# Attention and two feed-forward layers on one core: full-row key bits, reciprocals by transposes, key masks out of PSUM, small operations on ScalarE, values in two groups

## The chip, the cores and the metric

One core of a Trainium2 chip runs the whole program. Its engines work from queues of their own and meet at semaphores: TensorE (PE; its weight loads PEld), VectorE (DVE), ScalarE (ACT), GpSimd (POOL) and SyncE (SP), which issues the DMAs. The metric is the time of one execution on the device in microseconds; the median of 3 runs of the kernel before is 1600.83 us (1600.69 to 1601.49).

## The reference

```python
B, H, S, D = 2, 8, 768, 64                          # q, k, v: [B, H, S, D]; proj: [64, 6]
q_bits = (q @ proj > 0); k_bits = (k @ proj > 0)
mask = bucket(q_bits)[:, None] == bucket(k_bits)[None, :]      # all six bits the same
scores = where(mask, q @ k.T / sqrt(D), -1e9)
attn = exp(scores - max(scores)); attn = attn / (sum(attn) + 1e-9)
x = heads side by side of (attn @ v)                # [1536, 512]
h = x @ w_in;  x = (h * tanh(softplus(h))) @ w_out  # 512 -> 2048 -> 512
P = softmax-like gate of x, 8 rounds of row and column scaling
out = sum over 8 experts of P[:, e] * (relu(x @ w1[e]) @ w2[e])
```

## The kernel before, in words

Attention comes first and takes the first 272 us; the two feed-forward layers follow and keep TensorE in one queue to the end. Products that need more than the fast float32 format holds are made from a high and a low part of each operand.

Attention goes head by head: 16 heads, in 8 pairs. A step is one tile of 128 query rows of one head; a pair has 12 steps (s), its two heads taking turns. A chunk is six steps (i), three row tiles of both heads; there are 16 chunks (c), two to a pair. For each step TensorE makes scores of 128 by 768 into one of two wide PSUM buffers (`scores`, lines 266 and 267: a product of the heads and a product of the mask rows that adds a large number where the buckets differ). VectorE clamps them into `prob` with the row's extreme beside it (`clamp`, 380), ScalarE takes exponentials with the row sums (`exponentials`, 484), TensorE transposes the six 128 by 128 blocks in two halves (`turn`, 299), ScalarE moves the left half to `p_turned` (`move_left`, 493) and VectorE the right (`move_right`, 409). Scores run two steps ahead of the transposes. The right half of a step's transposes waits until VectorE has copied that of the step before, and scores wait until their buffer's last user but one is through (`items_used`).

When a chunk's six steps are through, TensorE multiplies its transposed rows with the values in three groups (`values`, 314), in steps 1, 3 and 5 of the next chunk: each matmul uses 64 columns of the array, one half for each head. The reciprocals of the row sums are made by VectorE (`invert`, 414, 417, 421: add epsilon, reciprocal, spread each to 64 columns), turned by TensorE in step 3 with three float32 matmuls against the identity (`reciprocals`, 327), moved by ScalarE (`move_recips`, 508), and multiplied in by VectorE at step 0 of the chunk after (`normalise`, 433).

The mask rows of a pair are prepared in the pair before. In step s = 6 TensorE makes the query bits, in step s = 7 the key bits (`bits`, 289): eight matmuls of 384 columns each into one of the two score buffers, in turn with the scores (`bits_item`, `score_item`). For the query every matmul has 128 rows; for the key the high part has 128 rows and the low part 64 (`pk_st[0:D]` with `k_mask[0:D]`, whose upper half holds the mask rows). VectorE turns the query bits to 0, 1 or -1 in bfloat16 (`compare`, 387) and ScalarE scales them (501); for the key VectorE compares (387), which frees the buffer, and then makes the two heads' mask rows from the result in SBUF (401). GpSimd splits the heads of the next pair meanwhile (lines 219 to 226, through the helper at 44), makes the low part of x (231), and at the end of attention splits the first weight slices (244, 246). SyncE's queue brings heads, values and weights.

The order on every engine is written out by hand in a function `step(n)` for each; no planner is involved. At the start the projection is split on GpSimd (203 to 209), TensorE waits for it (349), and VectorE makes the low parts of the first two heads.

Of the kernel before, what the change touches and what calls it, by code (L numbers as in the profile page):

```python
# [15 lines left out]
ALU = mybir.AluOpType  # L16
# [6 lines left out]
P = 128  # L23
# [23 lines left out]
def attention(nc, ctx, shared, q_t, k_t, v_p, proj_rows, mask_consts, slices):  # L47
# [35 lines left out]
    shared.prob_at = nc.sbuf_base  # L83
    prob = sb("prob", [P, 4, S])
    q_bits = sb("q_bits", [P, S], BF16)
    k_bits = sb("k_bits", [P, S], BF16)
    p_raw = sb("p_raw", [P, 2, P])
    assert nc.sbuf_base - shared.prob_at == 32 * NC

    shared.turned_at = nc.sbuf_base  # L90
    p_turned = sb("p_turned", [P, 2, 2, QT, HS])
    v_sb = sb("v_sb", [P, 4, QT, D])
    pq_hi = sb("pq_hi", [P, 2, P], F32R)
    pq_lo = sb("pq_lo", [P, 2, P], F32R)
    pk_st = sb("pk_st", [P, 2, P], F32R)
    consts = sb("mask_rows", [P, 6])
    one = sb("one", [P, 1])
    neg_max = sb("neg_max", [P, 4])
# [9 lines left out]
    consts_loaded = sem("consts_loaded")  # L108
    first_loaded = [sem(f"first_loaded{i}") for i in range(4)]
    proj_ready = sem("proj_ready")  # L110
    head_parts = sem("head_parts")
    q_copied = [sem(f"q_copied{i}") for i in range(4)]
    first_highs = sem("first_highs")
# [82 lines left out]
    def gpsimd(pool):  # L196
        pool.memset(one[:, :], 1.0).then_inc(proj_ready, 1)
        pool.memset(ident[:, :], 0.0).then_inc(proj_ready, 1)
        pool.wait_ge(proj_ready, 2)
        pool.affine_select(out=ident[:, :], in_=ident[:, :], compare_op=ALU.not_equal, fill=1.0,  # L200
                           base=0, pattern=[[-1, P]], channel_multiplier=1).then_inc(proj_ready, 1)
        pool.wait_ge(consts_loaded, 32)
        round_high(pool, pq_hi[:, :, :], p_raw[:, :, :], one[:, :]).then_inc(proj_ready, 1)
        round_high(pool, pk_st[:, :, :], p_raw[:, :, :], one[:, :]).then_inc(proj_ready, 1)
        pool.wait_ge(proj_ready, 5)
        pool.tensor_tensor(pq_lo[:, :, :], p_raw[:, :, :], as_f32(pq_hi[:, :, :]), ALU.subtract)\
            .then_inc(proj_ready, 1)
        pool.wait_ge(proj_ready, 6)
        pool.tensor_tensor(pk_st[D:P, :, :], p_raw[D:P, :, :], as_f32(pk_st[D:P, :, :]), ALU.subtract)\
            .then_inc(proj_ready, 1)  # L210

        def split(h):
            slot, raw = h % 4, h % 2
            pool.wait_ge(heads_loaded[raw], 32 * (h // 2))
            if h >= 4:

                pool.wait_ge(items_used, pair_scored(h // 2 - 2))
            q_low, k_low = q_st[D:P, slot, :], k_mask[0:D, slot, :]
            round_high(pool, q_st[:, slot, :], q_raw[:, raw, :], one[:, :]).then_inc(head_parts, 1)
            pool.wait_ge(head_parts, 4 * h + 1)  # L220
            pool.tensor_tensor(q_low, q_raw[D:P, raw, :], as_f32(q_low), ALU.subtract).then_inc(head_parts, 1)
            pool.wait_ge(head_parts, 4 * h + 2)
            round_high(pool, k_hi[:, slot, :], k_raw[:, raw, :], one[:, :]).then_inc(head_parts, 1)
            pool.wait_ge(head_parts, 4 * h + 3)
            pool.tensor_tensor(k_low, k_raw[0:D, raw, :], as_f32(k_hi[0:D, slot, :]), ALU.subtract)\
                .then_inc(head_parts, 1)
            pool.wait_ge(head_parts, 4 * h + 4)

        def x_low(pair):
            pool.wait_ge(x_hi_ready, pair + 1)  # L230
            pool.tensor_tensor(x_slice(x_lo, pair), o_norm[:, :], as_f32(x_slice(x_hi, pair)),
                               ALU.subtract).then_inc(x_lo_ready, 1)

        pool.wait_ge(proj_ready, 7)
        for pair in range(1, PAIRS):
            if pair >= 3:
                x_low(pair - 3)
            split(2 * pair)
            split(2 * pair + 1)
        x_low(PAIRS - 3)  # L240

        for u in range(4):
            pool.wait_ge(first_slices[u], 16)
            round_high(pool, w_hi[u], w_raw[:, u, :], one[:, :]).then_inc(slice_highs, 1)
            pool.wait_ge(slice_highs, u + 1)
            pool.tensor_tensor(w_lo[u], w_raw[:, u, :], as_f32(w_hi[u]), ALU.subtract)\
                .then_inc(shared.slice_lo, 1)
        x_low(PAIRS - 2)

    def tensor(pe):  # L250
        def scores(m):
            pair, t, side = place(m)
            slot, item = (2 * pair + side) % 4, score_item(m)
            if t == 0:
# [2 lines left out]
                if h >= 2:  # L257
                    pe.wait_ge(q_copied[h % 4], 16 * ((h - 2) // 4 + 1))
                pe.wait_ge(q_masked, h + 1)
                pe.wait_ge(k_masked, h + 1)  # L260
            pe.wait_ge(items_used, item - 1)
            q_cols = slice(t * P, (t + 1) * P)
            for c in range(2):
# [6 lines left out]
        def bits(pair, side):  # L270
# [8 lines left out]
            for c in range(2):  # L279
                cols = slice(c * HS, (c + 1) * HS)  # L280
                parts = []
                for j in range(2):
                    slot = (2 * pair + j) % 4
                    if side == 0:
                        parts += [(pq_hi[:, j, :], q_st[:, slot, cols]), (pq_lo[:, j, :], q_st[:, slot, cols])]
                    else:
                        parts += [(pk_st[:, j, :], k_hi[:, slot, cols]), (pk_st[0:D, j, :], k_mask[0:D, slot, cols])]
                for i, (w, x) in enumerate(parts):
                    last = pe.matmul(score_ps[item % 2][:, c, 0:HS], w, x, start=(i == 0), stop=(i == 3))  # L289
            last.then_inc(items_ready, 1)  # L290
# [12 lines left out]
        def values(c, part):  # L303
            pair = c // 2
            if part == 0:
# [3 lines left out]
                if c >= 1:  # L309

                    pe.wait_ge(recips_moved, c)
            for kt in (2 * part, 2 * part + 1):
                for side in range(2):
                    last = pe.matmul(out_ps[c % 2][D * side:D * side + D, 0:HS],  # L314
                                     v_sb[:, (2 * pair + side) % 4, kt, :], p_turned[:, c % 2, side, kt, :],
                                     start=(kt == 0), stop=(kt == QT - 1))
            if part == 2:
                last.then_inc(out_ready if c < CHUNKS - 1 else shared.values_done, 1)

        def reciprocals(c):  # L320
# [3 lines left out]
                pe.wait_ge(normed, c)  # L324
            for t in range(3):
                rows = inv_wide[:, t, :, :].rearrange("p j d -> p (j d)")
                last = pe.matmul(out_ps[(c + 1) % 2][:, t * P:(t + 1) * P], rows, ident[:, :],  # L327
                                 start=True, stop=True)
            last.then_inc(recips_ready, 1)

        def step(n):
            pair, s = divmod(n, PS)
            w, i = divmod(n, CS)
            if n + 2 < STEPS:
                scores(n + 2)
            if w >= 1 and i in (1, 3, 5):
                values(w - 1, i // 2)
            turn(n)
            if w >= 1 and i == 3:
                reciprocals(w - 1)  # L340
# [7 lines left out]
            pe.transpose(turn_ps[0][:, 0:P], ident[:, :], ident[:, :])  # L348
        pe.wait_ge(proj_ready, 7)
        bits(0, 0)  # L350
        bits(0, 1)
        scores(0)
        scores(1)
# [6 lines left out]
        hidden_tile(pe, shared, shared.hid[0], 0, 0)  # L360
        values(CHUNKS - 1, 0)
        values(CHUNKS - 1, 1)
        values(CHUNKS - 1, 2)
        reciprocals(CHUNKS - 1)
        pe.wait_ge(shared.slice_lo, 2)
        hidden_tile(pe, shared, shared.hid[1], 1, 0)
# [6 lines left out]
    def vector(dve, meanwhile):  # L373
# [7 lines left out]
                              score_ps[item % 2][:, :, 0:HS], -SCALE, -MASKED, ALU.mult, ALU.min,  # L381
                              accum_out=neg_max[:, slot:slot + 1]).then_inc(items_used, 1)

        def compare(bits, item, offset):

            dve.wait_ge(items_ready, item + 1)
            dve.tensor_scalar(bits[D:P, :].rearrange("p (c k) -> p c k", c=2),
                              score_ps[item % 2][D:P, :, 0:HS], 0.0, consts[D:P, offset:offset + 1],
                              ALU.is_gt, ALU.subtract).then_inc(items_used, 1)

        def query_bits(pair):
            if pair >= 1:
                dve.wait_ge(q_masked, 2 * pair)
            compare(q_bits, bits_item(pair, 0), 0)

        def key_bits(pair):
            item = bits_item(pair, 1)
            compare(k_bits, item, 1)
            dve.wait_ge(items_used, item + 1)
            for j in range(2):  # L400
                dve.tensor_scalar(k_mask[D:P, (2 * pair + j) % 4, :], k_bits[D:P, :], consts[D:P, 4 + j:5 + j],
                                  None, ALU.mult).then_inc(k_masked, 1)

        def move_right(n):
            c, t, side = n // CS, (n % CS) // 2, n % 2
# [4 lines left out]
                            turn_ps[1][:, 0:HS].rearrange("p (t q) -> p t q", t=3)).then_inc(right_moved, 1)  # L410

        def invert(c):
            dve.wait_ge(exps_ready, CS * (c + 1))
            dve.tensor_scalar(sum_eps[:, :], row_sum[:, c % 2, :, :].rearrange("p t j -> p (t j)"), EPS, None,
                              ALU.add).then_inc(eps_added, 1)
            dve.wait_ge(eps_added, c + 1)
            dve.reciprocal(inv_sum[:, :], sum_eps[:, :]).then_inc(inv_ready, 1)
            dve.wait_ge(inv_ready, c + 1)
            if c >= 1:
                dve.wait_ge(recips_ready, c)  # L420
            dve.tensor_copy(inv_wide[:, :, :, :].rearrange("p t j d -> p (t j) d"),
                            inv_sum[:, :].unsqueeze(2).to_broadcast([P, 6, D])).then_inc(inv_spread, 1)

        def normalise(c):
            cols = slice((c % 2) * HS, (c % 2 + 1) * HS)
# [10 lines left out]
        def step(n):  # L436
# [4 lines left out]
            if w >= 2 and i == 0:  # L441
                normalise(w - 2)
            move_right(n)
            if w >= 1 and i == 1:
                invert(w - 1)
            if s == 6 and pair + 1 < PAIRS:
                query_bits(pair + 1)
            if s == 7 and pair + 1 < PAIRS:
                key_bits(pair + 1)

        dve.memset(shared.ones[:, :], 1.0).then_inc(shared.ones_ready, 1)
        for h in range(2):
            dve.wait_ge(first_highs, h + 1)
# [23 lines left out]
    def scalar(act, meanwhile):  # L477
# [19 lines left out]
        def query_mask(pair):  # L497

            act.wait_ge(items_used, bits_item(pair, 0) + 1)
            for j in range(2):  # L500
                act.mul(q_mask[D:P, (2 * pair + j) % 4, :], q_bits[D:P, :], consts[D:P, 2 + j:3 + j])\
                   .then_inc(q_masked, 1)

        def move_recips(c):
            act.wait_ge(recips_ready, c + 1)
# [8 lines left out]
        def step(n):  # L514
            pair, s = divmod(n, PS)
            w, i = divmod(n, CS)
            move_left(n)
            if n + 2 < STEPS:
                exponentials(n + 2)
            if n + 3 == STEPS:  # L520
# [15 lines left out]
            act.activation(q_mask[0:D, h, :], q_raw[0:D, h, :], ACT.Copy).then_inc(head_parts, 4)  # L536
        act.wait_ge(consts_loaded, 32)
        query_mask(0)
        for m in range(2):
            exponentials(m)  # L540
        for n in range(STEPS):
            step(n)
        meanwhile()
        move_recips(CHUNKS - 1)
        for half in range(2):
# [654 lines left out]
```

## Time and profile before

| | |
|---|---|
| median of 3 runs | 1600.83 us (1600.69 to 1601.49) |
| the profiled execution | 1598.84 us, its span 1597.1 us |
| mean granted TensorE clock | 0.995 |
| busy share of the span | PE 99%, PEld 80%, DVE 29%, ACT 29%, POOL 24% |
| attention / the rest | until 272 us / from 272 us |

The page gives shares over the whole span, of which attention is a sixth; in attention VectorE and ScalarE are far busier than their 29%. A busy TensorE is not one at its peak: the records of successive matmuls overlap, and a matmul's start can wait inside what looks like busy time. The distance between the starts of successive groups tells what a group takes. A float32 matmul leaves two records, a transpose or a matmul in the fast format one; some records are missing.

### The profile page before, as it was taken

To read this page: it belongs to the slowest core of one execution; us is meant where nothing else is said; L and a number is where in the kernel's file an instruction comes from. 1 tells how busy PE (TensorE), PEld (TensorE's weight loads), DVE (VectorE), ACT (ScalarE), POOL (GpSimd) and SP (SyncE) were. 2 spreads that over 40 slices of the span, in tenths; PEclk is the share of its full clock that TensorE was granted. 3 is DMA by queue.
4 is the path that set the end of the run, shared out by engine and by line. 5 is a ranking of instruction groups with operands and counts; after the bars stand their busy time and mean duration, and the time that the engine had idled before them with its cause. 6 is when DMAs were issued, how large, how long until landed. Compare 5 with 4: busy or idle time off the path is not lost.

```text
span 1597.1 us, 17867 instructions
## 1 busy us (share of the span) xinstructions
PE 1579.0 (99%) x7409; PEld 1277.6 (80%) x7409; DVE 461.5 (29%) x813; ACT 459.4 (29%) x750; POOL 386.6 (24%) x192
## 2 busy tenths in 40 slices
PE   8999999999999999999999999999999999999999
PEld 6676666888888878888888888888888888888887
DVE  6777775112111233112112112111111121121121
ACT  5666656434444310211121121130121122112110
POOL 4454353444444300310220130040021012004000
PEclk8999999999999999999999999999999999999999
DMA  4222221322322200210120020020011012001000
GB/s 152 65 85 81 69 73 53 125 93 93 105 93 94 91 0 1 66 40 0 40 67 0 14 93 0 1 79 27 0 64 42 0 38 68 0 13 41 27 27 27
DMA packets 26400, 81.89 MB, mean 51 GB/s; under 512 B 3152, under 2 KB 5328, under 8 KB 26320
## 3 DMA queue, kind: packets, MB, share of 16 engines
q1 hardware_dynamic: 26320, 80.76, 15.4%
q8 instruction: 59, 0.97, 0.3%
q14 instruction: 21, 0.17, 0.0%
HBM read 74.85 MB, written 3.15 MB: 49 GB/s over the span
## 4 chain that ended last, share of the span: by engine, by line
PE 96%; DVE 2%; issue 1%; ACT 0%; DMA 0%; POOL 0%; SPq 0%; DVEq 0%
PE wide_ps L564 14%; PE wide_ps L565 14%; PE wide_ps L566 14%; PE ps L785 11%; PE ps L787 11%; PE ps L786 11%; PE ps L299 4%; PE ps L314 4%; PE ps L716 3%; PE ps L717 3%; PE ps L718 3%; PE wide_ps L289 2%; PE wide_ps L266 2%; PE wide_ps L267 2%; PE ps L327 1%
## 5 line engine op out<-in xcount | busy, mean ns | idle before, releaser
L864 ACT ACTIVATE g_hi<-wide_ps 128x512 fp32r<-128x512 f32 x192 | 114.8, 598 | 870.7 <-PE wide_ps L566 870.7
L963 DVE SCALAR_TENSOR_TENSOR g_lo<-wide_ps,g_hi 128x512 fp32r<-128x512 f32 x192 | 132.7, 691 | 778.9 <-ACT g_hi L864 778.9
L677 POOL TENSOR_TENSOR w_lo_early<-staged,w_hi_early 128x1024 fp32r<-128x1024 f32 x52 | 124.4, 2392 | 772.0 <-ACT w_hi_early L833 772.0
L564 PE MATMUL wide_ps<-x_hi,w_hi_early 128*128 128x512 f32 x480 | 187.1, 390 | 0.0
L564 PE MATMUL wide_ps<-x_hi,w_hi_late 128*128 128x512 f32 x480 | 186.8, 389 | 0.0
L566 PE MATMUL wide_ps<-x_hi,w_lo_early 128*128 128x512 f32 x480 | 186.8, 389 | 0.0
L565 PE MATMUL wide_ps<-x_lo,w_hi_early 128*128 128x512 f32 x480 | 186.8, 389 | 0.0
L566 PE MATMUL wide_ps<-x_hi,w_lo_late 128*128 128x512 f32 x480 | 186.8, 389 | 0.0
L565 PE MATMUL wide_ps<-x_lo,w_hi_late 128*128 128x512 f32 x480 | 186.7, 389 | 0.0
L677 POOL TENSOR_TENSOR w_lo_late<-staged,w_hi_late 128x1024 fp32r<-128x1024 f32 x56 | 133.8, 2394 | 172.6 <-ACT w_hi_late L833 172.6
L785 PE MATMUL ps<-w_hi_late,g_hi 128*128 128x512 f32 x384 | 149.9, 390 | 0.0
L785 PE MATMUL ps<-w_hi_early,g_hi 128*128 128x512 f32 x384 | 149.7, 390 | 0.0
L787 PE MATMUL ps<-w_lo_late,g_hi 128*128 128x512 f32 x384 | 149.5, 389 | 0.0
L786 PE MATMUL ps<-w_hi_late,g_lo 128*128 128x512 f32 x384 | 149.4, 389 | 0.0
L787 PE MATMUL ps<-w_lo_early,g_hi 128*128 128x512 f32 x384 | 149.4, 389 | 0.0
L786 PE MATMUL ps<-w_hi_early,g_lo 128*128 128x512 f32 x384 | 149.4, 389 | 0.0
L566 PEld LDWEIGHTS wide_ps<-x_hi,w_lo_early 128*128 128x128 f32 x480 | 90.1, 188 | 18.8
L564 PEld LDWEIGHTS wide_ps<-x_hi,w_hi_late 128*128 128x128 f32 x480 | 90.2, 188 | 18.7
L566 PEld LDWEIGHTS wide_ps<-x_hi,w_lo_late 128*128 128x128 f32 x480 | 90.1, 188 | 18.8
L564 PEld LDWEIGHTS wide_ps<-x_hi,w_hi_early 128*128 128x128 f32 x480 | 90.1, 188 | 18.6
L565 PEld LDWEIGHTS wide_ps<-x_lo,w_hi_early 128*128 128x128 f32 x480 | 90.1, 188 | 18.6
L565 PEld LDWEIGHTS wide_ps<-x_lo,w_hi_late 128*128 128x128 f32 x480 | 90.1, 188 | 18.6
(122 smaller groups left out, 2204.5 us busy)
## 6 DMA issues: line engine op xcount, KB each, us to landing
staged<-slices SPq DMA_DIRECT2D x108, 512.0 KB, 3.5
q_raw<-q_t SPq DMA_DIRECT2D x16, 384.0 KB, 3.0
k_raw<-k_t SPq DMA_DIRECT2D x16, 384.0 KB, 4.2
v_sb<-v_p SPq DMA_DIRECT2D x16, 192.0 KB, 2.5
out<-out_sb SPq DMA_DIRECT2D x12, 256.0 KB, 2.0
q_mask<-q_st SPq DMA_DIRECT2D x14, 192.0 KB, 3.1
w_raw<-slices SPq DMA_DIRECT2D x4, 512.0 KB, 7.6
gate_raw<-w_gate SPq DMA_DIRECT2D x1, 256.0 KB, 3.1
```

What stands on the lines that cost most here:

```text
L299: last = pe.transpose(turn_ps[half][:, kt * P:(kt + 1) * P], prob[:, n % 4, cols], ident[:, :])
L314: last = pe.matmul(out_ps[c % 2][D * side:D * side + D, 0:HS], v_sb[:, (2 * pair + side) % 4, kt, :], p_turned[:, c % 2, side, kt, :], sta ...
L564: pe.matmul(dst, w_hi[:, cols], shared.x_hi[:, c, xs], start=(c == 0), stop=False)
L565: pe.matmul(dst, w_hi[:, cols], shared.x_lo[:, c, xs], start=False, stop=False)
L566: last = pe.matmul(dst, w_lo[:, cols], shared.x_hi[:, c, xs], start=False, stop=(c == 3))
L677: pool.tensor_tensor(w_lo[u % 8], staged[:, u % 4, :], as_f32(w_hi[u % 8]), ALU.subtract)\
L716: pe.matmul(acc[i][:, :], w_hi[slot][:, cols], g_hi[:, g, :], start=(s == 0), stop=False)
L785: pe.matmul(acc[i][:, :], g_hi[:, g, rows], w_hi[slot][:, cols], start=(j == 0), stop=False)
L786: pe.matmul(acc[i][:, :], g_lo[:, g, rows], w_hi[slot][:, cols], start=False, stop=False)
L787: last = pe.matmul(acc[i][:, :], g_hi[:, g, rows], w_lo[slot][:, cols], start=False, stop=(j == M2 - 1))
L864: act.activation(g_hi[:, j % 4, :], hid[j % 2][:, :], ACT.Relu).then_inc(expert_hi, 1)
L963: dve.scalar_tensor_tensor(out=g_lo[:, j % 4, :], in0=hid[j % 2][:, :], scalar=0.0, in1=as_f32(g_hi[:, j % 4, :]), op0=ALU.max, op1=ALU.su ...
```

## The change

Key bits: a new operand `pk_top` holds the rounded projection in its upper 64 rows and zeros in its lower, so that the low part too is a product over 128 rows; the lower rows of `k_mask` are cleared at the start. VectorE then writes the two heads' mask rows by two compares straight from PSUM, the first of which tells that the key masks come and the second frees the buffer; the bfloat16 key bits and the two scalings from SBUF are gone. The query bits are compared with another operator, and ScalarE's scale for them takes other columns of the constants. Reciprocals: the three float32 matmuls against the identity become transposes; the addition of epsilon and the spreading go from VectorE to ScalarE, the reciprocal stays on VectorE one step earlier. Values: two groups of three key tiles, in steps 1 and 4, in place of three groups of two.

```diff
+    pk_top = sb("pk_top", [P, 2, P], F32R)
+    eps_col = sb("eps_col", [P, 1])
...
+        round_high(pool, pk_top[0:D, :, :], p_raw[0:D, :, :], one[0:D, :]).then_inc(proj_ready, 1)
...
-        pool.wait_ge(proj_ready, 7)
+        pool.wait_ge(proj_ready, 8)
...
-                pe.wait_ge(k_masked, h + 1)
+                pe.wait_ge(k_masked, pair + 1)
+                pe.wait_ge(items_used, bits_item(pair, 1) + 1)
...
-                        parts += [(pk_st[:, j, :], k_hi[:, slot, cols]), (pk_st[0:D, j, :], k_mask[0:D, slot, cols])]
+                        parts += [(pk_st[:, j, :], k_hi[:, slot, cols]), (pk_top[:, j, :], k_mask[:, slot, cols])]
...
-            for kt in (2 * part, 2 * part + 1):
+            for kt in range(3 * part, 3 * part + 3):
...
-                last = pe.matmul(out_ps[(c + 1) % 2][:, t * P:(t + 1) * P], rows, ident[:, :],
-                                 start=True, stop=True)
+                last = pe.transpose(out_ps[(c + 1) % 2][:, t * P:(t + 1) * P], rows, ident[:, :])
...
-            if w >= 1 and i in (1, 3, 5):
-                values(w - 1, i // 2)
+            if w >= 1 and i in (1, 4):
+                values(w - 1, i // 3)
...
         bits(0, 0)
+        pe.wait_ge(proj_ready, 8)
+        pe.wait_ge(cleared, 2)
         bits(0, 1)
...
         def key_bits(pair):
             item = bits_item(pair, 1)
-            compare(k_bits, item, 1)
-            dve.wait_ge(items_used, item + 1)
-            for j in range(2):
-                dve.tensor_scalar(k_mask[D:P, (2 * pair + j) % 4, :], k_bits[D:P, :], consts[D:P, 4 + j:5 + j],
-                                  None, ALU.mult).then_inc(k_masked, 1)
+            compare(k_mask[D:P, 2 * pair % 4, :], item, ALU.subtract, 1).then_inc(k_masked, 1)
+            compare(k_mask[D:P, 2 * pair % 4 + 1, :], item, ALU.subtract, 1).then_inc(items_used, 1)
...
         def invert(c):
-            dve.wait_ge(exps_ready, CS * (c + 1))
-            dve.tensor_scalar(sum_eps[:, :], row_sum[:, c % 2, :, :].rearrange("p t j -> p (t j)"), EPS, None,
-                              ALU.add).then_inc(eps_added, 1)
             dve.wait_ge(eps_added, c + 1)
+            if c >= 1:
+                dve.wait_ge(inv_spread, c)
             dve.reciprocal(inv_sum[:, :], sum_eps[:, :]).then_inc(inv_ready, 1)
-            dve.wait_ge(inv_ready, c + 1)
-            if c >= 1:
-                dve.wait_ge(recips_ready, c)
-            dve.tensor_copy(inv_wide[:, :, :, :].rearrange("p t j d -> p (t j) d"),
-                            inv_sum[:, :].unsqueeze(2).to_broadcast([P, 6, D])).then_inc(inv_spread, 1)
...
-            if w >= 1 and i == 1:
+            if w >= 1 and i == 0:
                 invert(w - 1)
...
+        dve.memset(as_f32(k_mask[D:P, :, :]), 0.0).then_inc(cleared, 1)
+        dve.memset(as_f32(pk_top[D:P, :, :]), 0.0).then_inc(cleared, 1)
...
+        def add_eps(c):
+            if c >= 1:
+                act.wait_ge(inv_ready, c)
+            act.wait_ge(exps_ready, CS * (c + 1))
+            act.activation(sum_eps[:, :], row_sum[:, c % 2, :, :].rearrange("p t j -> p (t j)"), ACT.Identity,
+                           bias=eps_col[:, 0:1]).then_inc(eps_added, 1)
+
+        def spread(c):
+            act.wait_ge(inv_ready, c + 1)
+            if c >= 1:
+                act.wait_ge(recips_ready, c)
+            act.activation(inv_wide[:, :, :, :].rearrange("p t j d -> p (t j) d"),
+                           inv_sum[:, :].unsqueeze(2).to_broadcast([P, 6, D]), ACT.Copy).then_inc(inv_spread, 1)
...
+            if w >= 1 and i == 0:
+                add_eps(w - 1)
             move_left(n)
+            if w >= 1 and i == 1:
+                spread(w - 1)
             if n + 2 < STEPS:
                 exponentials(n + 2)
```

## Rows read from the trace of the kernel before

**Rows 1.** The page: busy time by engine, and the chain of waits by engine.
```profile
PE 1579.0 (99%) x7409; PEld 1277.6 (80%) x7409; DVE 461.5 (29%) x813; ACT 459.4 (29%) x750; POOL 386.6 (24%) x192
...
PE 96%; DVE 2%; issue 1%; ACT 0%; DMA 0%; POOL 0%; SPq 0%; DVEq 0%
```
**Rows 2.** Timeline of PE, 90 to 108 us: start, duration, engine, line, operation.
```profile
91.45 0.42 PE L266 MATMUL wide_ps<-k_hi,q_st 128*128 128x384 f32 x1
...
92.32 1.51 PE L314 MATMUL ps<-p_turned,v_sb 128*64 128x384 f32 x8
93.77 0.88 PE L299 MATMUL ps<-ident,prob 128*128 128x128 f32 x6
94.40 0.42 PE L266 MATMUL wide_ps<-k_hi,q_st 128*128 128x384 f32 x1
...
95.18 0.82 PE L299 MATMUL ps<-ident,prob 128*128 128x128 f32 x6
95.75 0.42 PE L289 MATMUL wide_ps<-q_st,pq_hi 128*128 128x384 f32 x1
...
97.25 0.33 PE L266 MATMUL wide_ps<-k_hi,q_st 128*128 128x384 f32 x1
...
100.11 0.42 PE L289 MATMUL wide_ps<-k_hi,pk_st 128*128 128x384 f32 x1
...
103.06 0.45 PE L266 MATMUL wide_ps<-k_hi,q_st 128*128 128x384 f32 x1
```
**Rows 3.** Timeline of PE, one reciprocal group and the last values block.
```profile
75.26 0.83 PE L327 MATMUL ps<-ident,inv_wide 128*128 128x128 f32 x6
...
275.25 4.09 PE L314 MATMUL ps<-p_turned,v_sb 128*64 128x384 f32 x24
```
**Rows 4.** Line 421 (ns min/median/max), and the transposes behind its long execution.
```profile
L421 DVE COPY inv_wide<-inv_sum x16: 359/360/1475, 37.0 to 273.5; 128x384 f32<-128x384 f32 x16
...
88.11 0.55 PE L299 MATMUL ps<-ident,prob 128*128 128x128 f32 x3
...
89.12 0.55 PE L299 MATMUL ps<-ident,prob 128*128 128x128 f32 x3 [0.46 <-DVE p_turned L409]
```
**Rows 5.** Waits, 30 to 262 us: total us, times, longest us.
```profile
PE ps L299 <- DVE p_turned L409: 6.1, 7, 3.3
```
**Rows 6.** Timeline around the last pair's key masks, 226 to 246 us.
```profile
233.05 4.84 DVE L401 TENSOR_SCALAR k_mask<-k_bits,mask_rows 64x768 fp32r<-64x768 bf16 x2
...
239.42 0.55 PE L299 MATMUL ps<-ident,prob 128*128 128x128 f32 x3 [3.29 <-DVE p_turned L409]
...
240.39 0.42 PE L266 MATMUL wide_ps<-k_hi,q_st 128*128 128x384 f32 x1
...
244.19 1.51 PE L314 MATMUL ps<-p_turned,v_sb 128*64 128x384 f32 x8
```
**Rows 7.** Windows: busy us by engine, then granted clock, DMA share, GB/s.
```profile
22.90:31.30 8.40, 8.40 (x62) 7.59 (x61) 8.31 (x19) 8.26 (x19) 6.34 (x4) 1.00 0.45 137
...
240.80:244.10 3.30, 3.30 (x14) 2.85 (x12) 1.52 (x3) 2.22 (x6) 3.22 (x3) 0.50 0.00 0
40.00:72.20 32.20, 31.72 (x198) 22.54 (x197) 24.38 (x49) 20.50 (x42) 15.02 (x9) 1.00 0.25 75
```
**Rows 8.** Timeline of the start: VectorE's first key masks, TensorE's first scores.
```profile
16.03 3.31 DVE L401 TENSOR_SCALAR k_mask<-k_bits,mask_rows 64x768 fp32r<-64x768 bf16 x2
...
17.53 0.66 PE L266 MATMUL wide_ps<-k_hi,q_st 128*128 128x384 f32 x1 [2.60 <-DVE k_mask L401]
```
**Rows 9.** Timeline of VectorE, 90 to 100 us: clamp, right copy, query compare.
```profile
91.08 0.96 DVE L380 TENSOR_SCALAR_CACHE_REDUCE prob<-wide_ps 128x768 f32<-128x768 f32 x1 [0.66 <-PE wide_ps L267]
...
91.96 0.55 DVE L409 COPY p_turned<-ps 128x384 f32<-128x384 f32 x1
...
97.52 1.02 DVE L387 TENSOR_SCALAR q_bits<-wide_ps,mask_rows 64x768 bf16<-64x768 f32 x1 [0.24 <-PE wide_ps L289]
```
**Rows 10.** Groups of instructions by line: ScalarE's copy of 128 by 384.
```profile
L508 ACT ACTIVATE inv_sb<-ps 128x384 f32<-128x384 f32 x16 | 7.5, 472 | 2.7 <-PE ps L327 2.7
```

More of the change, by code:

```diff
@@ L85, in attention @@
     q_bits = sb("q_bits", [P, S], BF16)
-    k_bits = sb("k_bits", [P, S], BF16)
     p_raw = sb("p_raw", [P, 2, P])
-    assert nc.sbuf_base - shared.prob_at == 32 * NC
+    pq_hi = sb("pq_hi", [P, 2, P], F32R)
+    pk_st = sb("pk_st", [P, 2, P], F32R)
+    assert nc.sbuf_base - shared.prob_at >= 32 * NC
     shared.turned_at = nc.sbuf_base
@@ L110, in attention @@
     proj_ready = sem("proj_ready")
+    cleared = sem("cleared")
+    eps_set = sem("eps_set")
     head_parts = sem("head_parts")
@@ L316, in values @@
                                      start=(kt == 0), stop=(kt == QT - 1))
-            if part == 2:
+            if part == 1:
                 last.then_inc(out_ready if c < CHUNKS - 1 else shared.values_done, 1)
@@ L362, in tensor @@
         values(CHUNKS - 1, 1)
-        values(CHUNKS - 1, 2)
         reciprocals(CHUNKS - 1)
@@ L382, in clamp, with compare @@
                               accum_out=neg_max[:, slot:slot + 1]).then_inc(items_used, 1)
-        def compare(bits, item, offset):
+        def compare(rows, item, op, offset):
             dve.wait_ge(items_ready, item + 1)
-            dve.tensor_scalar(bits[D:P, :].rearrange("p (c k) -> p c k", c=2),
-                              score_ps[item % 2][D:P, :, 0:HS], 0.0, consts[D:P, offset:offset + 1],
-                              ALU.is_gt, ALU.subtract).then_inc(items_used, 1)
+            return dve.tensor_scalar(rows.rearrange("p (c k) -> p c k", c=2), score_ps[item % 2][D:P, :, 0:HS],
+                                     0.0, consts[D:P, offset:offset + 1], ALU.is_gt, op)
         def query_bits(pair):
@@ L393, in query_bits @@
                 dve.wait_ge(q_masked, 2 * pair)
-            compare(q_bits, bits_item(pair, 0), 0)
+            compare(q_bits[D:P, :], bits_item(pair, 0), ALU.not_equal, 0).then_inc(items_used, 1)
         def key_bits(pair):
             item = bits_item(pair, 1)
-            compare(k_bits, item, 1)
-            dve.wait_ge(items_used, item + 1)
-            for j in range(2):
-                dve.tensor_scalar(k_mask[D:P, (2 * pair + j) % 4, :], k_bits[D:P, :], consts[D:P, 4 + j:5 + j],
-                                  None, ALU.mult).then_inc(k_masked, 1)
+            compare(k_mask[D:P, 2 * pair % 4, :], item, ALU.subtract, 1).then_inc(k_masked, 1)
+            compare(k_mask[D:P, 2 * pair % 4 + 1, :], item, ALU.subtract, 1).then_inc(items_used, 1)
         def move_right(n):
@@ L449, in step @@
                 key_bits(pair + 1)
+        dve.memset(eps_col[:, :], EPS).then_inc(eps_set, 1)
+        dve.memset(as_f32(k_mask[D:P, :, :]), 0.0).then_inc(cleared, 1)
+        dve.memset(as_f32(pk_top[D:P, :, :]), 0.0).then_inc(cleared, 1)
         dve.memset(shared.ones[:, :], 1.0).then_inc(shared.ones_ready, 1)
@@ L500, in query_mask @@
             for j in range(2):
-                act.mul(q_mask[D:P, (2 * pair + j) % 4, :], q_bits[D:P, :], consts[D:P, 2 + j:3 + j])\
+                act.mul(q_mask[D:P, (2 * pair + j) % 4, :], q_bits[D:P, :], consts[D:P, 4 + j:5 + j])\
                    .then_inc(q_masked, 1)
+        def add_eps(c):
[10 more added lines that the diff above has]
+                           inv_sum[:, :].unsqueeze(2).to_broadcast([P, 6, D]), ACT.Copy).then_inc(inv_spread, 1)
         def move_recips(c):
@@ L538, in scalar @@
         query_mask(0)
+        act.wait_ge(eps_set, 1)
         for m in range(2):
@@ L542, in scalar @@
             step(n)
+        add_eps(CHUNKS - 1)
+        spread(CHUNKS - 1)
         meanwhile()
```

2 lines of the change are left out of this document (removed).

## The prediction

> **What bounds the kernel now.** I read the page first: TensorE is busy for 99% of the span and holds 96% of the chain of waits [rows 1]. So time is gained only where TensorE's own queue gets shorter, or where TensorE stands still. The change touches attention alone, the first 272 us. There I read TensorE's timeline, not its busy time: matmuls overlap, so what a group costs is the distance from its first start to the next group's first start. In steady state these distances repeat to a hundredth [rows 2]: the four score matmuls of a step take 0.78 us (94.40 to 95.18), six transposes 0.57 (95.18 to 95.75), the eight query-bit matmuls 1.50 (95.75 to 97.25), the eight key-bit matmuls 2.95 (100.11 to 103.06), a values group of eight records 1.45 (92.32 to 93.77). Around a values group the scores before it take 0.87 and the transposes behind it 0.63, so each group costs 0.15 at its borders. Then I read who TensorE waits for: from 30 to 262 us the wait list has its one large entry for TensorE's matmuls in the right half of the transposes, which waits for VectorE's copy seven times, 6.1 us, longest 3.3 [rows 5].
>
> **The change part by part.** I count seven pairs with bits inside the stream (the eighth, the first of all, is in the start-up), sixteen chunks with a reciprocal, fifteen with values inside the stream (the sixteenth's run as one block of 24 records in either kernel).
>
> *Full-row key bits.* Key bits and query bits are each eight matmuls of 384 columns. The query's stand 1.50/8 = 0.19 apart, the key's 2.95/8 = 0.37. What sets the key's apart in the code is that every second one uses 64 rows of the array, the others 128. With all on 128 rows I take the query's price: 2.95 - 1.50 = 1.45 saved, 7 times: 10.2 us. From below the gain is 0 (the rows are not the reason), from above 1.45.
>
> *Values in two groups.* In the last block, 24 records against a group's 8 take (4.09 - 1.51)/16 = 0.161 us more per record [rows 3]. A group of twelve is then 1.45 + 4 x 0.161 = 2.09. Three groups cost 3 x (1.45 + 0.15) = 4.80 a chunk, two 2 x (2.09 + 0.15) = 4.48: 0.32 saved, 15 times, 4.8 us.
>
> *Reciprocals by transposes.* Three float32 matmuls leave six records, 0.83 us with overlap, as long as six transposes (0.82) [rows 2, 3]. Three transposes are half of that; half of 0.57 is 0.29, and I take 0.30 saved, 16 times: 4.8 us (0.29 to 0.34).
>
> *Small operations to ScalarE.* In the even chunks VectorE's copy that spreads the reciprocals lasts 1.47 us while GpSimd works; the median of its executions is 0.36 [rows 4]. Behind it the next clamp and copy come late, and the second half of the transposes starts 1.01 after the first (88.11 to 89.12) where 0.33 would do: 0.7 lost. Six of the seven waits of rows 5 are these (6.1 - 3.3 = 2.8 of idle time, 0.46 each, besides the pipeline's refill): 6 x 0.7 = 4.2 us. They go with the copy; the reciprocal that stays is off TensorE's path, as it is needed two steps later. ScalarE gains 16 x (the spread, by the nearest row a copy of the same shape from PSUM, 0.47 [rows 10]; the addition on six columns, between nothing and that, 0.2 taken). It is busy for 20.5 of the 32.2 us of a pair [rows 7], so 1.3 more fits; what it delays is the left copy queued behind it, counted below.
>
> *Key masks straight out of PSUM.* Two effects. In the last pair with bits VectorE's two masks took 4.84 us from first to last [rows 6] beside GpSimd's weight work, and TensorE stood 3.29 us. With the masks read from PSUM that goes: a compare of this form takes 1.02 [rows 9]. The granted clock fell to 0.50 behind that wait [rows 7]; the stretch of scores, transposes, scores took 3.80 (240.39 to 244.19 [rows 6]) in place of 0.78 + 0.57 + 0.87 = 2.22, so 1.6 more comes back: 4.9 in all.
>
> The other effect is a loss, and it is the largest uncertain term. Before, the score buffer is free after the first compare; now it is free after the second. Put a key-bit group's start at 0. VectorE begins 1.77 behind it (as 95.75 to 97.52 for the query [rows 2, 9]); two compares of 1.02 with a few hundredths between end at 3.85. TensorE runs bits 1.50, scores 0.78, transposes 0.57, and at 2.85 wants that buffer for the next scores: it waits until 3.90, 1.05 us. Then VectorE, with a clamp from 3.9 (its copy 0.88 behind it, 0.55 long, as 91.08 and 91.96 [rows 9]), ends the right copy at 5.33, while the second half of the following transposes is due at 3.90 + 0.78 + 0.33 = 5.01: 0.37 more, as no values group stands in that step any longer to cover it. With 0.1 for ScalarE's left copy behind the spread, I take 1.5, 7 times: 10.5 us lost. Bounds: 0.4 (a second compare as quick as half a mask pair) to 2.5 (all of the second compare and a clamp late).
>
> *Fewer steps with values.* Four of six steps now have scores and transposes alone: 1.35 us for TensorE, and VectorE's clamp and copy (0.88 + 0.47) take the same [rows 2, 9], so no slack is left there. How much that costs the first chunk shows, which has no values: six steps in about 8.4 us [rows 7], 1.40 each, 0.05 over 1.35. For two such steps a chunk, 15 chunks: 1.5 us lost.
>
> *Start.* The first scores begin at 17.53 behind VectorE's masks, which run from 16.03 for 3.31 [rows 8]. With key bits 1.45 shorter the compares start near 16.0 - 1.0 - 1.45 = 13.5 and end at 15.7: the scores begin 1.8 earlier (0.5 if the slow clock takes it back, up to 3.6, as the second head's mask ended at 19.34). The new clearing of 3328 columns would take VectorE 3.1 us at the spread's 0.36 for 384 columns [rows 4], and nothing at best; it lies where VectorE waits for the first head's load. The extra rounding on GpSimd lies under the query bits. If both covers were gone it would cost those 3 us once.
>
> Gains 10.2 + 4.8 + 4.8 + 4.2 + 4.9 + 1.8 = 30.7; losses 10.5 + 1.5 = 12.0; net 18.7. The profiled execution's 1598.84 us becomes 1580.1. It lies 2.0 under the median of the runs; the same 18.7 off 1600.83 gives 1582. Everything behind attention is TensorE's unbroken queue and only starts sooner.
>
> Rows 7 show the granted clock at 1.00, the 2.4 GHz level, through the first chunk, whose TensorE work is scores and transposes alone. The Trainium skill ("TensorE: Matmul & The Clock Gate", Part 4: PE-mode transpose) says that transposes don't count as work for the clock as matmuls do; by that, a change that takes matmuls for transposes and lines up steps without values invites the half clock, the rival "clock in every chunk" below. The trace speaks against the rule here, so by it I leave the sum as it is.
>
> **The rivals.**
>
> *The clock falls at the key wait.* The granted clock stayed up through the 0.7 us stalls and fell behind the one of 3.29 [rows 4, 6, 7]. The new wait, 1.05 and then 0.37, lies between. If it falls each time, at 1.6 apiece, 7 x 1.6 = 11.2 are lost: 1593. Against it: TensorE works between the two parts.
>
> *The key wait is hidden.* If the second compare ends before TensorE asks, the 10.5 stay in hand: 1571.5. For it speaks only that VectorE has less to do in the pair; against it the order of the buffer's users, which is fixed.
>
> *The rows aren't the reason.* Key bits keep 2.95, because their operands alternate or for their weights. The query's weights and operands alternate too, at 0.19. Then 10.2 are missing: about 1592.
>
> *The other side: the clock in every chunk.* Place: the two steps in a row without values, where TensorE now hangs on VectorE's copy. If the clock fell once in each of 15 chunks, 15 x 1.6 = 24 would be lost: 1606. It decides from 12 falls on (18.7/1.6). Against it the first chunk at 1.00.
>
> **How the numbers follow.** Forecast 62%, key wait hidden 8%, clock at the key wait 13%, rows not the reason 8%, clock in every chunk 5%, the rest for something unseen. About 0.2% (3.2 us) is what a measurement of this kernel can tell from no change. Forecast and the three rivals below 1594 are all faster; the last and some of the unseen are slower or level: faster 0.89, same 0.04, slower 0.07. The range goes from 1573 (key wait at 0.4, that is 7.7 less) to 1593 (clock at the key wait, rows not the reason); the forecast's own is 1576 to 1588.
>
> **What would show it.** Key-bit matmuls 0.19 apart and a group of 1.5; values groups of twelve records at 2.1; three records to a reciprocal; no copy of 1.47 on VectorE and no 3.29 wait; and as the new entry of the wait list, TensorE's scores on VectorE's key mask, seven times near 1.05. Granted clock below 1.00 between 30 and 260 us, or a wait of TensorE in every chunk, would make me wrong.

## The result, and the profile after

The changed kernel takes 1582.6 us (median of 4 runs, 1582.23 to 1583.59) against 1600.76 for the kernel before (with a fourth run): a ratio of 0.9887 (95% interval 0.987 to 0.9904). The forecast was 1582. Profile against profile the gain is smaller than the forecast's 18.7: 1598.84 to 1582.23, 16.6. The medians differ by 18.2 because the profiled execution of before lay 1.9 under its median and that of after 0.4. So by the profiles the sum was 2.1 too high, and that the time was met within 0.6 is in part luck.

The page of the kernel after:

```profile
PE 1560.8 (99%) x7361; PEld 1270.8 (80%) x7361; DVE 437.2 (28%) x776; ACT 461.4 (29%) x782; POOL 386.2 (24%) x193
...
PE 95%; ACT 2%; POOL 1%; DMA 1%; issue 0%; DVE 0%; SPq 0%; DVEq 0%; POOLq 0%
```

TensorE is still the bound [rows 1]; ScalarE, at 0% of the chain of waits before, now has 2%. The timeline shows where it is late. This is the stretch around the last key bits, with the lines that answer to [rows 2, 3 and 6]:

```profile
216.09 2.16 PE L319 MATMUL ps<-p_turned,v_sb 128*64 128x384 f32 x12
...
218.18 0.88 PE L304 MATMUL ps<-ident,prob 128*128 128x128 f32 x6
...
218.76 0.49 ACT L494 ACTIVATE p_turned<-ps 128x384 f32<-128x384 f32 x1 [3.31 <-PE ps L304]
...
218.81 0.42 PE L294 MATMUL wide_ps<-k_hi,pk_st 128*128 128x384 f32 x1
...
220.28 0.33 PE L271 MATMUL wide_ps<-k_hi,q_st 128*128 128x384 f32 x1
...
220.48 1.96 DVE L392 TENSOR_SCALAR k_mask<-wide_ps,mask_rows 64x768 fp32r<-64x768 f32 x2 [0.83 <-PE wide_ps L294]
...
220.98 0.82 PE L304 MATMUL ps<-ident,prob 128*128 128x128 f32 x6
...
221.34 1.76 ACT L502 ACTIVATE q_mask<-q_bits,mask_rows 64x768 fp32r<-64x768 bf16 x2
221.46 1.82 POOL L235 TENSOR_TENSOR x_lo<-o_norm,x_hi 128x768 fp32r<-128x768 f32 x1 [13.45 <-ACT x_hi L527]
...
222.50 0.44 PE L271 MATMUL wide_ps<-k_hi,q_st 128*128 128x384 f32 x1 [0.70 <-DVE k_mask L392]
...
223.12 0.49 ACT L494 ACTIVATE p_turned<-ps 128x384 f32<-128x384 f32 x1
...
223.36 0.55 DVE L412 COPY p_turned<-ps 128x384 f32<-128x384 f32 x1
...
223.76 0.85 PE L304 MATMUL ps<-ident,prob 128*128 128x128 f32 x6 [0.30 <-ACT p_turned L494]
...
224.44 0.49 PE L332 MATMUL ps<-ident,inv_wide 128*128 128x128 f32 x3
...
224.69 0.42 PE L271 MATMUL wide_ps<-k_hi,q_st 128*128 128x384 f32 x1
```

Read the starts. Key bits take 218.81 to 220.28, 1.47 us in place of 2.95. Twelve records of values take 2.09 (216.09 to 218.18). The reciprocals are three records in 0.25. VectorE's two compares last 1.96 beside GpSimd where its two masks lasted 4.84 [rows 6]. The scores of 222.50 were due at 220.98 + 0.57 = 221.55: they wait 0.95 for the key mask, as the buffer is free only behind the second compare. The transposes of 223.76 were due 0.78 later, at 223.28: they wait 0.48, for ScalarE's left copy, which stands behind 1.76 us of query masks. The waits from 28 to 243 us:

```profile
PE wide_ps L271 <- DVE k_mask L392: 4.9, 7, 0.7
...
PE ps L304 <- ACT p_turned L494: 1.8, 6, 0.3
...
PE wide_ps L294 <- POOL k_mask L229: 0.7, 1, 0.7
...
PE ps L304 <- DVE p_turned L412: 0.2, 1, 0.2
```

The entry of [rows 5], 6.1 us with one wait of 3.3, is down to 0.2; the seven waits on the key mask and six of the transposes for ScalarE are new, and so is one on GpSimd's split of heads. From 243 to 262 us, in the last chunk, two more waits for ScalarE's left copy come, 0.73 and 0.34. The granted clock is 1.00 from 30 to 250 us.

### The profile page after: what moved, and what is told of

It is laid out like the page before. It is cut to its first block, busy times and chain, and to the rows that moved or that the text cites. A ratio compares the mean times of both kernels' runs of the same rounds, so it can differ in the third digit from the quotient of the medians.

```text
span 1580.4 us, 17813 instructions
## 1 busy us (share of the span) xinstructions
PE 1560.8 (99%) x7361; PEld 1270.8 (80%) x7361; DVE 437.2 (28%) x776; ACT 461.4 (29%) x782; POOL 386.2 (24%) x193
## 4 chain that ended last, share of the span: by engine, by line
PE 95%; ACT 2%; POOL 1%; DMA 1%; issue 0%; DVE 0%; SPq 0%; DVEq 0%; POOLq 0%
PE wide_ps L588 14%; PE wide_ps L586 14%; PE wide_ps L587 14%; PE ps L807 11%; PE ps L809 11%; PE ps L808 11%; PE ps L319 4%; PE ps L304 4%; PE ps L738 3%; PE ps L740 3%; PE ps L739 3%; PE wide_ps L271 2%; PE wide_ps L272 2%; PE wide_ps L294 1%; ACT q_mask L502 1%; DMA k_raw<-k_t 1%
## 5 line engine op out<-in xcount | busy, mean ns | idle before, releaser
L586 PEld LDWEIGHTS wide_ps<-x_hi,w_hi_late 128*128 128x128 f32 x480 | 90.1, 188 | 18.7
L587 PEld LDWEIGHTS wide_ps<-x_lo,w_hi_early 128*128 128x128 f32 x480 | 90.1, 188 | 18.7
L587 PEld LDWEIGHTS wide_ps<-x_lo,w_hi_late 128*128 128x128 f32 x480 | 90.1, 188 | 18.7
L588 PEld LDWEIGHTS wide_ps<-x_hi,w_lo_late 128*128 128x128 f32 x480 | 90.0, 188 | 18.7
```

Source lines behind the costliest of these rows:

```text
L586: pe.matmul(dst, w_hi[:, cols], shared.x_hi[:, c, xs], start=(c == 0), stop=False)
L587: pe.matmul(dst, w_hi[:, cols], shared.x_lo[:, c, xs], start=False, stop=False)
L588: last = pe.matmul(dst, w_lo[:, cols], shared.x_hi[:, c, xs], start=False, stop=(c == 3))
```

## The experiments

All are edits of the changed kernel. Each was timed beside the kernel before, whose medians were 1600.28 beside experiments 1 to 4, 1599.44 beside 5 to 8 and 1599.07 beside 9 to 11 (single runs from 1595.78 to 1603.07); so times from different sets compare to about 1 us. They are set against the changed kernel's 1582.6.

**1. The second key mask by a DMA.**

```diff
+        def copy_key(pair):
+            sp.wait_ge(items_used, bits_item(pair, 1) + 1)
+            sp.dma_start(as_f32(k_mask[D:P, 2 * pair % 4 + 1, :]), as_f32(k_mask[D:P, 2 * pair % 4, :]))\
+              .then_inc(k_copied, 16)
...
+                if pair >= 1 and side == 1:
+                    pe.wait_ge(k_copied, 16 * pair)
...
+            if pair >= 1:
+                compare(k_mask[D:P, 2 * pair % 4, :], item, ALU.subtract, 1).then_inc(items_used, 1)
+                return
```

> The second head's mask rows are copied by a DMA from the first head's, so the score buffer is free after one compare (first pair as before). Theory 1 (the buffer that the second compare holds is what binds after the key bits): TensorE's wait of about 0.95 us per pair for the key mask goes and the time falls by 7 x 0.95 = 6.6 us, from 1582.6 to about 1576. Theory 2 (ScalarE's queue binds just as late: its left copy stands behind 1.76 us of query masks, and the transposes behind those scores wait for it anyway): the scores start 0.95 earlier and the transposes wait 0.95 longer; time 1581.5 to 1582.6.

Measured 1581.67 (1581.05 to 1582.31), as theory 2 said. The wait on the key mask is gone and has moved to the next instruction; this is the run's timeline behind its key bits:

```profile
66.86 1.75 ACT L516 ACTIVATE q_mask<-q_bits,mask_rows 64x768 fp32r<-64x768 bf16 x2
...
67.08 0.44 PE L282 MATMUL wide_ps<-k_hi,q_st 128*128 128x384 f32 x1
...
68.64 0.49 ACT L508 ACTIVATE p_turned<-ps 128x384 f32<-128x384 f32 x1
...
69.27 0.84 PE L315 MATMUL ps<-ident,prob 128*128 128x128 f32 x6 [1.22 <-ACT p_turned L508]
```

The scores start on time at 67.08, and the transposes wait 1.22 for ScalarE.

**2. Query masks early on ScalarE.** `query_mask` stands ahead of `move_left` in step s = 7:

```diff
+            if s == 7 and pair + 1 < PAIRS:
+                query_mask(pair + 1)
             move_left(n)
...
-            if s == 7 and pair + 1 < PAIRS:
-                query_mask(pair + 1)
```

> ScalarE makes the two query masks at the head of step s = 7, before its left copy, where it stands idle for 3.3 us while TensorE works on values; nothing else is changed. Theory 1 (buffer held by the second compare): the 0.95 wait per pair stays, the 0.48 of the transposes on ScalarE turns into 0.35 on VectorE's right copy; 7 x 0.13 = 0.9 us less, 1581.7. Theory 2 (ScalarE's queue alone binds): 7 x 1.4 less, 1573.

Measured 1581.62 (1581.12 to 1582.9), as theory 1 said. The 1.0 gained is no more than two sets can be told apart by; the waits of this run from 28 to 243 us carry the argument. The buffer wait stays, and the transposes' second half waits for VectorE's right copy, seven times, where it waited for ScalarE's left one:

```profile
PE wide_ps L271 <- DVE k_mask L392: 4.9, 7, 0.7
PE ps L304 <- DVE p_turned L412: 1.2, 7, 0.2
```

**3. Both.** The two edits above together.

> Both edits together: key mask of the second head by DMA, and query masks early. If the two queues bind one behind the other, neither edit alone gives much and both give 7 x 1.1 = 7.9 us: 1574.7. If only one of them binds, this run is as that one alone (1576 or 1573).

Measured 1575.05 (1574.62 to 1576.18): 7.5 less, where each alone gives 0.9 to 1.0. Two queues are late at the same place, and either hides the other. What is left is the third:

```profile
67.14 0.44 PE L282 MATMUL wide_ps<-k_hi,q_st 128*128 128x384 f32 x1
...
67.95 0.49 PE L315 MATMUL ps<-ident,prob 128*128 128x128 f32 x3
...
68.00 0.55 DVE L426 COPY p_turned<-ps 128x384 f32<-128x384 f32 x1
...
68.61 0.55 PE L315 MATMUL ps<-ident,prob 128*128 128x128 f32 x3 [0.17 <-DVE p_turned L426]
```

Here VectorE's right copy ends at 68.55, and the second half starts at 68.61 where 68.28 (0.33 behind the first) would do.

**4. Key masks from SBUF again.** The diff's old compare and scalings, and the query's old operator and constants:

```diff
-            compare(k_mask[D:P, 2 * pair % 4, :], item, ALU.subtract, 1).then_inc(k_masked, 1)
-            compare(k_mask[D:P, 2 * pair % 4 + 1, :], item, ALU.subtract, 1).then_inc(items_used, 1)
+            compare(k_bits[D:P, :], item, ALU.subtract, 1).then_inc(items_used, 1)
+            dve.wait_ge(items_used, item + 1)
+            for j in range(2):
+                dve.tensor_scalar(k_mask[D:P, (2 * pair + j) % 4, :], k_bits[D:P, :], consts[D:P, 4 + j:5 + j],
+                                  None, ALU.mult).then_inc(k_masked, 1)
```

> Key masks as in the kernel before: one compare into bfloat16 frees the buffer, two scalings from SBUF make the masks; the rest is the changed kernel. Theory (this part costs the key wait and gives back the stall beside GpSimd in the last pair): the wait of scores on the key mask goes, the transposes still wait for ScalarE, so next to nothing is gained in six pairs; in the last pair VectorE's scalings stand beside GpSimd's weight work again and 3.5 us of wait plus 1.6 of slow clock come back: about 1587. Rival (the key wait is the largest loss of the change): 10 less and 5 more, 1577.5.

Measured 1605.32 (1604.26 to 1606.5), 22.7 more; both expectations were far off. The timeline of this run:

```profile
104.23 1.82 POOL L236 TENSOR_TENSOR x_lo<-o_norm,x_hi 128x768 fp32r<-128x768 f32 x1 [13.34 <-ACT x_hi L530]
...
104.31 2.69 DVE L407 TENSOR_SCALAR k_mask<-k_bits,mask_rows 64x768 fp32r<-64x768 bf16 x2
...
106.53 0.52 PE L304 MATMUL ps<-ident,prob 128*128 128x128 f32 x3 [1.24 <-ACT p_turned L497]
...
108.53 0.80 PE L304 MATMUL ps<-ident,prob 128*128 128x128 f32 x3 [1.48 <-DVE p_turned L415]
```

and the same two instructions in the kernel before:

```profile
102.35 1.85 POOL L231 TENSOR_TENSOR x_lo<-o_norm,x_hi 128x768 fp32r<-128x768 f32 x1 [12.95 <-ACT x_hi L512]
...
104.23 1.16 DVE L401 TENSOR_SCALAR k_mask<-k_bits,mask_rows 64x768 fp32r<-64x768 bf16 x2
```

Before, GpSimd's subtraction ended at 104.20 and the masks began at 104.23: they missed each other by 0.03 us, and by 0.03 to 0.05 in six of the seven pairs. In this run the masks begin 0.08 behind the start of GpSimd's subtraction and take 2.69 in place of 1.16. Counted from the start of the key bits, two parts of the change bring them together: the masks come 1.4 us earlier, as the key bits are shorter by that, and x's high part, which GpSimd waits for, comes 0.4 later, as ScalarE's spread now stands ahead of it. TensorE then waits twice, and from the third of the seven pairs on the clock falls too. Windows of one pair each in this run (busy by engine, then the clock):

```profile
69.30:101.60 32.30, 29.58 (x193) 21.85 (x191) 23.07 (x44) 20.69 (x46) 14.98 (x9) 1.00 0.25 74
103.00:136.90 33.90, 31.18 (x192) 23.01 (x191) 23.15 (x44) 20.71 (x46) 14.98 (x9) 0.95 0.23 71
```

The changed kernel's pair takes 30.6. So in this kernel, with its other parts in place, reading the masks from PSUM is worth 22.7 us, not the 4.9 less 10.5 that the forecast read from the profile of before.

**5. The key's low part over 64 rows again.**

```diff
-                        parts += [(pk_st[:, j, :], k_hi[:, slot, cols]), (pk_top[:, j, :], k_mask[:, slot, cols])]
+                        parts += [(pk_st[:, j, :], k_hi[:, slot, cols]), (pk_top[0:D, j, :], k_mask[0:D, slot, cols])]
```

> The key's low part is a product over 64 rows again; all else is the changed kernel. Theory (the rows set the price): the key-bit group takes 2.95 us in place of 1.47, the waits behind it shrink only a little (0.85 in place of 0.95 for the buffer, about 0.4 for the transposes), about 1.3 more in each of 7 pairs: 1591.7. Rival (operands or weights set it): 1582.6.

Measured 1593.38 (1593.0 to 1594.83), 10.8 more. The rows set the price, as nothing else in the group is changed: in this run the full-row matmuls stand as far from their neighbours as the half-row ones.

```profile
69.14 0.42 PE L294 MATMUL wide_ps<-k_hi,pk_st 128*128 128x384 f32 x1
69.50 0.44 PE L294 MATMUL wide_ps<-k_mask,pk_top 64*128 64x384 f32 x1
69.87 0.44 PE L294 MATMUL wide_ps<-k_hi,pk_st 128*128 128x384 f32 x1
...
72.09 0.44 PE L271 MATMUL wide_ps<-k_hi,q_st 128*128 128x384 f32 x1
```

**6. Values in three groups again.** `values` in steps 1, 3 and 5, two key tiles each:

```diff
-            for kt in range(3 * part, 3 * part + 3):
+            for kt in (2 * part, 2 * part + 1):
...
-            if w >= 1 and i in (1, 4):
-                values(w - 1, i // 3)
+            if w >= 1 and i in (1, 3, 5):
+                values(w - 1, i // 2)
```

> Values in three groups in steps 1, 3 and 5 again; all else is the changed kernel. Theory 1 (a group costs its borders, and the steps without values cost little): 15 x 0.30 = 4.5 us more, 1587. Theory 2 (a values group is the cover under which ScalarE and VectorE catch up, so two groups open waits): the borders cost 4.5 more, but 0.19 in step 3, 0.15 in steps 5 and 0 of each chunk and 0.48 in each pair behind the key bits go, 8 us: 1579.

Measured 1578.94 (1578.66 to 1580.04), 3.7 less than the changed kernel, as theory 2 said: this part of the change loses. It saves 15 x 0.3 at the groups' borders and uncovers more than that in waits: of the list from 28 to 243 us only the seven on the key mask are left in this run.

**7. Reciprocals by matmuls again.** `pe.matmul(..., start=True, stop=True)` in place of `pe.transpose`.

> Reciprocals by three float32 matmuls against the identity again; all else is the changed kernel. Theory (TensorE's queue is the bound there): six records of 0.11 in place of three, 0.34 a chunk, 16 times: 5.4 us more, 1588. Rival (the waits ahead of that group hide it): 1582.6.

Measured 1587.67 (1587.09 to 1588.74), 5.1 more, 0.32 a chunk.

**8. Epsilon and spreading on VectorE, at step 0.** The three operations of the old `invert`, called at `i == 0`; `add_eps` and `spread` are gone from ScalarE.

> Epsilon and the spreading of the reciprocals are on VectorE again, but at step 0 of a chunk, where the reciprocal stands now, not at step 1; all else is the changed kernel. Theory 1 (moving them to ScalarE took away the stalls beside GpSimd): 0.7 us in six chunks come back, 1586.8. Theory 2 (at step 0 a values group follows and covers VectorE, locked or not, and ScalarE's queue, which is late in step 3, is relieved of 0.4): no stall comes back and 0.15 to 0.2 a chunk is gained, 1580.

Measured 1587.84 (1587.7 to 1588.77), 5.2 more. The stalls come back, as theory 1 said. The values group that follows is too short a cover for them:

```profile
48.24 0.87 DVE L417 TENSOR_SCALAR sum_eps<-row_sum 128x6 f32<-128x6 f32 x1
...
49.37 1.83 DVE L424 COPY inv_wide<-inv_sum 128x384 f32<-128x384 f32 x1
...
52.60 0.55 PE L304 MATMUL ps<-ident,prob 128*128 128x128 f32 x3 [0.91 <-DVE p_turned L412]
```

From 48.24 VectorE is held until 51.20, 1.4 us beyond the values group that ends at 49.79, in every even chunk. This is not the price of the change's part: the kernel before had the three operations in step 1.

**9. Four things early on ScalarE.** Spread, x's high part, query masks and the move of the reciprocals all stand ahead of `move_left` in the steps with values:

```diff
-            move_left(n)
             if w >= 1 and i == 1:
                 spread(w - 1)
+            if w >= 3 and w % 2 == 1 and i == 1:
+                x_high((w - 3) // 2)
+            if s == 7 and pair + 1 < PAIRS:
+                query_mask(pair + 1)
+            if w >= 1 and i == 4:
+                move_recips(w - 1)
+            move_left(n)
...
-            if w >= 1 and i == 4:
-                move_recips(w - 1)
...
```

> ScalarE does the spreading, x's high part, the query masks and the move of the turned reciprocals ahead of its left copy in the steps with values, where it stands idle; the second key compare stays as it is. Theory (the small waits of the steps without values, 0.12 to 0.19 twice a chunk, are ScalarE's queue, and the buffer wait of 0.95 is not): 15 x 0.33 = 5 and 7 x 0.13 = 0.9 us less than the changed kernel, 1576.7. Rival (those waits are VectorE's or the engines' handshakes): 1581.6, as with the query masks alone.

Measured 1578.44 (1577.47 to 1578.74), 3.2 under experiment 2 where 4.9 was expected and the rival said none. ScalarE's small waits go: the scores of steps 0 and 3, at 0.91 and 0.94 in the changed kernel, take 0.79. Part comes back, as the transposes behind them take 0.63 for 0.60 and 0.72 for 0.69; that is 0.1 to 0.2 a chunk, not 0.33. In the last chunk the waits of 0.73 and 0.34 are one of 0.5.

**10. The best: experiments 9 and 1 together.**

> ScalarE's early order and the second head's key mask by DMA together, values in two groups. Theory (three waits in a row, each of which hid the next, are all gone but VectorE's right copy behind the key bits, 0.35): the run with DMA and early query masks, 1575.1, less 5 us: 1570. Rival (other waits come up): 1575.

Measured 1572.46 (1572.09 to 1573.11), ratio to before 0.9831 (0.9816 to 0.9845), 10.1 under the changed kernel: between the two expectations.

**11. The best with values in three groups.**

> As the run before, but values in three groups in steps 1, 3 and 5. Theory (a third group is worth its 0.30 of borders only as cover for late engines; with these in time it is a loss): 4.5 us of borders back, 7 x 0.3 of VectorE's wait covered: 1572.5. Rival (the cover is needed still): below 1570.

Measured 1573.2 (1573.02 to 1573.42); 0.7 more than experiment 10; the spans of the two profiled executions are 1571.1 and 1571.2. Neither side: with ScalarE and the buffer in time the third group neither gains nor loses what could be told apart here.

## Why the prediction was right, step by step

As steps from the kernel before to the kernel after, every term of the sum has the sign that was forecast, and most have the size. *Full rows*: 1.45 a group said, 1.48 found; experiment 5 shows the cause. *Values*: twelve records in 2.09 said and found; the 0.32 a chunk is right as TensorE's cost. *Reciprocals*: 4.8 said, 5.1 by experiment 7. *Small operations*: the stalls of 0.7 went; experiment 8 brings stalls back, at 5.2, from another step, so the 4.2 itself is not measured. The addition on six columns took 0.30 on ScalarE, not 0.2. The Trainium skill ("ScalarE: Activation LUTs", What ACT_TABLE_LOAD costs) puts an activation with a pointer as its bias at 280 ns and 0.833 ns a column; the trace agrees (0.28 to 0.30 in its 16 executions). *Last pair*: the 3.29 wait went, and with it the fallen clock.

By place: a regular pair takes 30.6 in place of 32.2, 1.6 less in each of six, where the terms make 1.7. The start gives 1.08 for 1.8. The last pair and the last chunk, up to the last block of values (275.25 [rows 3], now at 259.00), give 5.5 for 6.7; there the waits of 0.73 and 0.34 are new, of which the forecast had none. One slip in the range: with the key wait at 0.4 the lower end is 1582 - 7.7 = 1574.3, not 1573.

*The key wait* is the step that was right in sum and wrong in its parts. Said: 1.05 for the buffer, 0.37 for VectorE's right copy, 0.1 for ScalarE: 1.5. Found: 0.95 and 0.48, 1.43, but the second is ScalarE's. VectorE was late too: its right copy of 223.36 ends at 223.91, where the second half was due at 223.61, but ScalarE's wait covered that; it shows where ScalarE is in time (experiments 2 and 3). I had taken ScalarE's free time in a pair (20.5 of 32.2 us busy) as room for more work, and counted its spread in the queue ahead of the left copy, not the 1.76 us of query masks. What decides is the order in its queue. That is why "free the buffer" looked like the cure and alone gave 0.9 (experiment 1).

*Fewer steps with values* is the mis-sized term: 1.5 said. The chunk without values that I took it from has no spread and no move of reciprocals on ScalarE. Found, in one chunk of the kernel after, with the two waits of its last chunk below:

```profile
212.29 0.42 PE L271 MATMUL wide_ps<-k_hi,q_st 128*128 128x384 f32 x1
...
213.20 0.85 PE L304 MATMUL ps<-ident,prob 128*128 128x128 f32 x6
...
213.81 0.42 PE L294 MATMUL wide_ps<-q_st,pq_hi 128*128 128x384 f32 x1
...
251.04 0.85 PE L304 MATMUL ps<-ident,prob 128*128 128x128 f32 x6 [0.73 <-ACT p_turned L494]
...
255.45 0.85 PE L304 MATMUL ps<-ident,prob 128*128 128x128 f32 x6 [0.34 <-ACT p_turned L494]
```

Scores take 0.91 for 0.78, transposes 0.61 for 0.57: 0.17 at this place in each of 15 chunks, and about 0.2 in step 3 of the even ones, some 3.9 in all; experiment 9 gets about half of it back by ScalarE's order alone. With 7 x 0.48 of the key wait that is 7.3 and outweighs the 4.5 to 4.8 of the groups' borders by some 2.7; experiment 6 measures 3.7, with 0.4 left of the last chunk's 1.1. So the two groups, which the forecast made a gain of 4.8 less 1.5, are a loss as a part, and it had no such case among its rivals. Its last sign of being wrong, a wait of TensorE in every chunk, came true in this small form: the list of waits doesn't show it, the starts do.

*Start*: 1.8 said. The first scores begin 1.24 earlier, at 16.29, and the last transposes ahead of the first bits in the stream 2.03 (28.71 for 30.74). The bits begin only 1.08 earlier (30.24 for 31.32), as they now wait 0.70 for GpSimd's split of the second pair's heads, which ends at 30.19, for 29.47 before. This wait changes from one trace to the next: experiments 3, 9 and 11 show 0.2 to 0.5 of it, the others none.

*The rivals.* The key wait was not hidden, and the rows are the reason (experiment 5). The clock did not fall at the key wait or in a chunk. That it can fall behind waits of this kind is shown by experiment 4: waits of 1.24 and 1.48 in a row cost a pair 33.90 - 32.30 = 1.6 us of clock, the price that was taken from [rows 6]. Not every pair with these waits lost it, and what decides between them wasn't tried. Three transposes for six records of matmul, and steps of scores and transposes alone, left the clock at 1.00. The Trainium skill ("TensorE: Matmul & The Clock Gate", Part 4: PE-mode transpose) says that a transpose doesn't count as busy for the clock the same way; no run here bears that out. At the start of the kernel before, TensorE runs 26 transposes and nothing else: the early ones stand 0.21 us apart, the last nine 0.11.

The largest difference between a term and a part's worth doesn't show in the time: the masks out of PSUM. The sum charged them 10.5 for the key wait and credited 4.9, which is near what is found between before and after. Experiment 4 says that without them the other parts would have pushed the old masks onto GpSimd's subtraction in six of the seven pairs. So a term of such a sum doesn't say what leaving its part out would cost: here one part that was charged a loss is worth 22.7, and one that was credited a gain costs 3.7.

## What to carry to other kernels

When a wait is about to be removed, list every engine's queue at that place: here three were late at one place, one behind the other, and either of two cures alone gave 1 us, both together 7.5. Work that can run anywhere belongs ahead of the copy that the bound engine waits for, in the stretch where its engine stands idle for a long matmul group. And two SBUF operations of VectorE and GpSimd that don't collide in a trace may miss each other by 0.03 us; any change of timing can bring them together, so price them as if they collided.

## What the runs showed of the hardware

A 64-row matmul between 128-row ones doubles the distance of both kinds, 0.37 for 0.18 to 0.19. VectorE's scaling from SBUF took 1.16 for two when GpSimd had just ended and 2.69 when GpSimd had started 0.08 before; the compares from PSUM kept 1.96 for two while GpSimd's subtraction ran. The Trainium skill ("SBUF — State Buffer", Who interferes with whom) says that VectorE and GpSimd share one pair of ports, which either holds for a whole instruction, and that a VectorE instruction with at most one SBUF input, outside its two-port modes, doesn't contend for it; these rows agree. Clearing 64 by 3072 and 64 by 256 took VectorE 2.62 and 0.27 us, together 2.89, under the 3.1 taken as its bound.
